# The ab product of a fused attention and two-MLP kernel as seven block products, with attention and the W3 w_out product in two stages through memory

### What does this kernel compute?

```python
def _attn_ref(q, k, v):            # (8, 8, 576, 64) each, in chunks of 64 keys
    scores = scale * np.matmul(q_c, k_c.transpose(0, 1, 2, 4, 3))
    scores = scores - np.max(scores, axis=-1, keepdims=True)
    attn = np.exp(scores)
    attn = attn / (np.sum(attn, axis=-1, keepdims=True) + 1e-09)
    out = np.matmul(attn, v_c)
    ...
def _moe_ref(x, w1, w2, w3, w_out):    # d_model 512, d_ff 1024
    a = x @ w1
    b = x @ w2
    h = a * b @ w3
    return (h @ w_out).astype(np.float32)
...
def _moe2_ref(x, w_in, w_out, alpha):  # d_model 512, d_ff 2048
    h = x @ w_in
    g = np.maximum(h, 0.0) + alpha * np.minimum(h, 0.0)
    return (g @ w_out).astype(np.float32)
...
    x = np.ascontiguousarray(attn_out.transpose(0, 2, 1, 3)).reshape(B * S, H * D)
    x = _moe_ref(x=x, **moe_kwargs)
    return _moe2_ref(x=x, **moe2_kwargs)
```

### What does the change do?

Phase A becomes two stages.

- Stage 1 makes a and b for a block of 1024 tokens (the last has 512) by seven block products for each f, on three banks a step, the steps overlapping in TensorE's order. Attention is done in couples of two pairs, one couple in two steps; x and its sums T1 to T4 are split into seven operands for each block. ab goes to memory.
- The operands of W1 and W2 need sums too (GpSimd): four are made in the prologue and four in the first steps; the odd ones are kept in memory and come back through a ring of two.
- The prologue holds the attention of four couples (two groups) and the scores of a fifth, where it held one group's; W3 w_out goes to memory.
- Stage 2 loads W3 w_out and ab, splits them, and makes y for nine groups one after the other.
- Phase B's arithmetic and order stay; places in SBUF, banks and some of its waits differ.

The core of the diff:

```diff
+    COUPLES = PAIRS * GROUPS // 2
+    PROLOGUE_COUPLES = 4
+    # places in the prologue, four to a step of the W3 w_out product
+    SCORES_AT = (2, 16, 30, 44, 58)
+    TRANSPOSE_AT = (11, 25, 39, 53)
+    ATTEND_AT = (14, 28, 42, 56)
...
-            def phase_a(t, par, with_attention):
-                def dense(b, which, f, ready):
-                    for k in range(KX):
-                        mm = product(bank[b][:, :], lambda e: wab[f][:, e, which, k, :],
-                                     lambda e: x[par][:, e, k, :], k == 0, k == KX - 1)
-                    mm.then_inc(ready, 1)
...
+            def a_product(s, j):
+                n, f = divmod(s, FA)
+                b = BANKS_A[s % 2][(0, 1, 2, 0, 1, 2, 1)[j]]
+                op = xop if n < LAST else xop_half
+                if f == 0:
+                    pe.wait_ge(xop_lo[j], n + 1)
...
+                for k in range(2):
+                    mm = product(bank[b][:, 0:width(n)], lambda e: wab_op(f)[:, e, W_OF[j], k, :],
+                                 lambda e: op[j][:, e, k, :], k == 0 and j not in (3, 6), k == 1, onto=j in (3, 6))
+                mm.then_inc(prod_done[j], 1)
+
+            for j in range(3):
+                a_product(0, j)
+            for s in range(A_STEPS):
+                follows = s + 1 < A_STEPS
+                if attend_in(s) is not None:
+                    transpose_probs(attend_in(s))
+                a_product(s, 3)
+                if follows:
+                    a_product(s + 1, 0)
+                a_product(s, 4)
+                a_product(s, 5)
+                if attend_in(s) is not None:
+                    attend(attend_in(s))
+                if follows:
+                    a_product(s + 1, 1)
+                a_product(s, 6)
+                if follows:
+                    a_product(s + 1, 2)
+                if scores_after(s) is not None:
+                    scores(scores_after(s))
...
+            for m in range(TILES):
+                contract(m)
...
+            def ab2(s):              # GpSimd
+                nc.gpsimd.tensor_tensor(w, w, ga_v[s % 2][:, 0:width(n)], ALU.mult).then_inc(ab2_made, 1)
...
+            a_u2(0)                  # VectorE
+            a_v(0)
+            for s in range(A_STEPS):
+                n, f = divmod(s, FA)
+                follows = s + 1 < A_STEPS
+                couple = softmax_in(s)
+                if couple is not None:
+                    for i in range(2):
+                        shift(2 * couple + i)      # row maximum, subtraction
+                if n and f == 0:
+                    x_lo(n, T3)
+                    x_lo(n, B22)
+                a_c22(s)
+                if n < LAST and f == FA - 1:
+                    x_lo(n + 1, T2)
+                if couple is not None:
+                    invert(2 * couple)             # row sum, reciprocal
+                a_c12(s)
+                if couple is not None:
+                    invert(2 * couple + 1)
+                if follows:
+                    a_u2(s + 1)
+                if n and f == 0:
+                    x_lo(n, T4)
+                if n < LAST and f == FA - 2:
+                    x_lo(n + 1, B11)
+                if n < LAST and f == FA - 1:
+                    x_lo(n + 1, T1)
+                a_c21(s)
+                ab1(s)
+                if follows:
+                    a_v(s + 1)
+                if n < LAST and f == FA - 1:
+                    x_lo(n + 1, B21)
+                if s in (2, 3, 4, 5):
+                    wab_split_lo(s + 2)
...
+            for m in range(4, TILES):
+                ab_lo(m)
```

More of the change, by code:

```diff
@@ L37, in attention_bilinear_prelu @@
     SCALE = 1.0 / 8.0
-    ROWS = 8
     W = 1024
+    HALF = TOK // 2
     RAW_SLOTS = 4
     W3T_SLOTS = 8
[L42 to L59, removed]
     AHEAD = 2
@@ L240, in _ @@
         @block.sync
         def _(sp):
[L242 to L256, removed]
@@ L270, in _, with load_raw @@
[L270 to L274, removed]
+            def load_raw(r):
+                if r >= RAW_SLOTS:
+                    sp.wait_ge(w_hi_ready, r - RAW_SLOTS + 1)
+                    sp.wait_ge(w_lo_ready, r - RAW_SLOTS + 1)
+                if r < FA:
+                    sp.dma_start(raw[slot(r)][:, :], w3t_wo[r]).then_inc(raw_loaded[slot(r)], 16)
+                else:
+                    sp.dma_start(raw[slot(r)][:, 0:TOK], w3t_rest[r - FA]).then_inc(raw_loaded[slot(r)], 16)
@@ L336, in load_g @@
                 sp.dma_start(g_raw[m % G_SLOTS][:, :, :], src).then_inc(g_loaded[m % G_SLOTS], 16)
-            load_y(0)
-            for i in range(PREP_EARLY + 3):
-                load_w(i)
+            load_raw(0)
+            load_qk(0)
+            load_raw(1)
+            load_v(0)
+            load_raw(2)
+            load_wab(0)
+            load_raw(3)
+            sp.dma_start(alpha_sb[:, :], alpha).then_inc(alpha_loaded, 16)
+            for s in range(2 * FA):
+                if s + RAW_SLOTS < 2 * FA:
+                    load_raw(s + RAW_SLOTS)
+                for c in range(PROLOGUE_COUPLES):
+                    if s == SCORES_AT[c] // 4 + 1:
+                        load_qk(c + 1)
+                    if s == ATTEND_AT[c] // 4 + 1:
+                        load_v(c + 1)
+                if s in (4, 8, 12):
+                    load_wab(s // 4)
+                    if s == 8:
+                        store_wab(1)
@@ new lines, in _ @@
+            load_qk(5)
+            store_wab(3)
+            for s in range(A_STEPS):
+                if s:
+                    store_ab(s - 1)
+                if s == 0:
+                    load_wab(4)
+                if s % 2 and 4 + (s + 1) // 2 < COUPLES:
+                    load_v(4 + (s + 1) // 2)
+                if s % 2 and 5 + (s + 1) // 2 < COUPLES:
+                    load_qk(5 + (s + 1) // 2)
+                if s == 2:
+                    load_wab(5)
+                if s == 3:
+                    load_wab(6)
+                if s == 4:
+                    store_wab(5)
+                    load_wab(7)
+                if s == 6:
+                    store_wab(7)
+                if s % 2 == 0 and s >= 6 and s + 3 < A_STEPS:
+                    load_ring(s + 3)
+                if s == FA * LAST + 1:
+                    for f in range(FA):
+                        load_w3o(f)
+                if s == FA * LAST + 2:
+                    for m in range(AB_RAW):
+                        load_ab(m)
@@ L341, in _ @@
+            store_ab(A_STEPS - 1)
+            for m in range(AB_RAW, TILES):
+                load_ab(m)
+                if m == 4 * FA:
+                    load_y(0)
+                if m == 6 * FA:
+                    load_w(0)
+                    load_w(1)
+                if m == 7 * FA + 2:
+                    load_w(2)
+                if m == 8 * FA + 2:
+                    load_w(3)
+            load_w(4)
+            load_w(5)
             for n in range(BLOCKS):
@@ L369, in _, with build @@
         def _(pool):
+            def build(c):
+                for i in range(2):
+                    n = 2 * c + i
+                    pool.wait_ge(qk_loaded[i], 16 * (c + 1))
+                    if c:
+                        pool.wait_ge(scores_ready, n - 1)
+                    for h in range(2):
+                        part = slice(D * h, D * h + D)
+                        nc.gpsimd.tensor_copy(
+                            k_bd[i][part, :, part],
+                            qk[i][part, 1, :].rearrange("p (c k) -> p c k", k=D),
+                        ).then_inc(diag_built, 1)
+                pool.wait_ge(diag_built, 4 * (c + 1))
@@ new lines, in wab_sums, with wab_split_lo @@
+            def wab_sums(f):
+                pool.wait_ge(wab_loaded, 16 * (f + 1))
+                if f == 4:
+                    pool.wait_ge(xop_lo[B22], 1)
+                    pool.wait_ge(xt2_made, 1)
+                elif f:
+                    pool.wait_ge(wab_lo, f)
+                rw = wab_raw[f // 4]
+                sums(rw[:, 0, :], rw[:, 1, :], wab_sum[f // 4], wab_summed, 4 * f)
+            def wab_split_lo(f):
+                pool.wait_ge(wab_hi, f + 1)
+                for dst, src in wab_parts(f):
+                    last = nc.gpsimd.tensor_tensor(dst[:, LO], src, dst[:, HI].bitcast(F32), ALU.subtract)
+                last.then_inc(wab_lo, 1)
@@ L395, in _ @@
-            for hp in range(PAIRS):
-                build(0, hp)
-            with pool.Fori(0, GROUPS - 1) as t:
-                for hp in range(PAIRS):
-                    build(t + 1, hp)
+            for i in range(2):
+                nc.gpsimd.memset(probs_t[i][:, :, :, :], 0.0).then_inc(probs_t_zeroed, 1)
+            pool.wait_ge(probs_t_zeroed, 2)
+            build(0)
+            for c in range(PROLOGUE_COUPLES):
+                wab_sums(c)
+                pool.wait_ge(wab_summed, 4 * c + 4)
+                build(c + 1)
+                wab_split_lo(c)
```

(251 more changed lines are left out.)

794 lines of the change are left out of this document (457 added, 337 removed).

### Where does the old version spend its time?

How to read it: one execution, slowest core, us unless ns; L and a number is a source line. 1 busy time by engine, 2 the same in 40 slices (tenths; PEclk the granted TensorE clock), 3 DMA queues, 4 the chain that set the end, 5 groups by cost and what they waited for, 6 DMA issues and landing times.

```text
span 1491.7 us, 18619 instructions
## 1 busy us (share of the span) xinstructions
PE 1468.0 (98%) x7488; PEld 1215.3 (81%) x7488; DVE 666.1 (45%) x959; ACT 408.9 (27%) x684; POOL 186.2 (12%) x174
## 2 busy tenths in 40 slices
PE   7999999999999999999999999999979999999998
PEld 6788888888888888888887888888968888888887
DVE  5553323232323333333235353534396665555660
ACT  4443232323222222323333121312122222222221
POOL 2010000010100000002673020201340000000000
PEclk9999999999999999999999999999999999999999
DMA  6421111111111111011244343433744333333320
GB/s 233 169 92 71 43 72 43 64 50 53 61 43 71 43 71 43 29 30 72 83 155 169 126 157 114 155 119 134 237 148 151 122 99 120 127 127 127 127 99 29
DMA packets 64143, 152.16 MB, mean 102 GB/s; under 512 B 6336, under 2 KB 10432, under 8 KB 62912
## 3 DMA queue, kind: packets, MB, share of 16 engines
q1 hardware_dynamic: 57584, 132.15, 25.8%
q10 hardware_dynamic: 6480, 18.88, 3.2%
HBM read 94.38 MB, written 56.62 MB: 101 GB/s over the span
## 4 chain that ended last, share of the span: by engine, by line
PE 91%; POOL 2%; DMA 2%; DVE 2%; ACT 1%; issue 1%; SPq 0%; ACTq 0%; DVEq 0%; POOLq 0%
PE bank L481 29%; PE bank L482 28%; PE bank L485 28%; PE bank L519 2%; PE bank L496 2%; POOL wop L454 1%; PE bank L507 1%; DMA g_dram<-gt 1%; DVE neg L1051 0%; ACT probs_t L707 0%; ACT wop L806 0%; DMA g_half<-gt 0%; DVE g_raw L1054 0%; DVE gt L1006 0%; DMA y_dram<-y_out 0%
## 5 line engine op out<-in xcount | busy, mean ns | idle before, releaser
L481 PE MATMUL bank<-wo,g_hl 128*128 128x512 f32 x576 | 224.9, 391 | 4.8 <-DVE gt L1006 2.6
L481 PE MATMUL bank<-x,wab 128*128 128x512 f32 x576 | 229.4, 398 | 0.0
L485 PE MATMUL bank<-wo,g_hl 128*128 128x512 f32 x576 | 224.6, 390 | 0.0
L482 PE MATMUL bank<-wo,g_hl 128*128 128x512 f32 x576 | 224.6, 390 | 0.0
L485 PE MATMUL bank<-x,wab 128*128 128x512 f32 x576 | 224.5, 390 | 0.0
L482 PE MATMUL bank<-x,wab 128*128 128x512 f32 x576 | 224.4, 390 | 0.0
L1006 DVE TENSOR_TENSOR gt<-bank,gt 128x512 f32<-128x512 f32 (+1 forms) x200 | 124.8, 635 | 182.3 <-PE bank L485 150.5
L481 PE MATMUL bank<-yop,wop 128*128 128x512 f32 x448 | 174.5, 390 | 2.1 <-ACT gt L826 1.5
L482 PE MATMUL bank<-yop,wop 128*128 128x512 f32 x448 | 174.3, 389 | 0.0
L485 PE MATMUL bank<-yop,wop 128*128 128x512 f32 x448 | 174.3, 389 | 0.0
L973 DVE TENSOR_TENSOR ab<-bank,a_sb 128x512 f32<-128x512 f32 x72 | 49.5, 688 | 272.1 <-PE bank L485 272.1
(11 more groups left out here) (88 smaller groups left out, 1875.4 us busy)
## 6 DMA issues: line engine op xcount, KB each, us to landing
g_dram<-gt SPq DMA_DIRECT2D x128, 256.0 KB, 2.4
g_raw<-g_dram SPq DMA_DIRECT2D x64, 512.0 KB, 4.1
stage<-qkv SPq DMA_DIRECT2D x36, 768.0 KB, 5.8
y_dram<-y_out ACTq DMA_DIRECT2D x9, 1024.0 KB, 3.9
yb<-y_dram SPq DMA_DIRECT2D x18, 512.0 KB, 6.4
out<-o_sb ACTq DMA_DIRECT2D x36, 256.0 KB, 4.2
raw<-w3t_wo SPq DMA_DIRECT2D x8, 512.0 KB, 6.3
raw<-w_ab SPq DMA_DIRECT2D x8, 512.0 KB, 3.6
```

The costliest lines, as they stand in the source:

```text
L481: nc.tensor.matmul(dst, stat(HI), mov(HI), start=first, stop=False, skip_group_check=onto)
L482: nc.tensor.matmul(dst, stat(LO), mov(HI), start=False, stop=False, skip_group_check=onto)
L485: return nc.tensor.matmul(dst, stat(HI), mov(LO), start=False, stop=last, skip_group_check=onto)
```

### How fast was the old version?

| what | value |
|---|---|
| time, median of 3 runs | 1494.03 us (1491.9 to 1495.13) |
| profiled execution, its own time | 1493.45 us |
| profiled execution, span of the core | 1491.7 us |
| TensorE (PE) busy | 1468.0 us, 98% of the span, 7488 matmuls |
| VectorE (DVE) busy | 666.1 us, 45% |
| ScalarE (ACT) busy | 408.9 us, 27% |
| GpSimd (POOL) busy | 186.2 us, 12% |
| DMA | 152.16 MB, mean 102 GB/s |
| granted TensorE clock | 0.999 of full speed |

### What was expected?

The prediction took TensorE to bound the kernel where the change acts: 1494 us, less 43.5 us of matmuls, plus 23.5 us of returning waits, gives 1474 us, range 1456 to 1491, with a 0.84 chance of being faster.

### What happened to the run time?

Slower: a run takes 2.3% more time than it did.

The changed kernel takes 1528.29 us (median of 4 runs, 1527.95 to 1529.21) where the kernel before takes 1493.96 us (median of 4): ratio 1.0232, 95% interval 1.0215 to 1.0250. It is slower by 34 us; the prediction said 20 us faster.

What follows compares the result with a forecast made beforehand.

Steps and rivals of the forecast that it cites:

- A matmul of 512 columns costs 0.227 us of issue, and 192 fewer save 43.5 us: ab product of eight groups: 1536 to 1344 matmuls, each priced at 0.227 us of issue, not its 0.39 us duration.
- The waits that come back are 23.5 us: Whole kernel: block borders 10 to 12 us, prologue 8 us, late transposes and new stage borders 3 us; 23.5 us added.
- Borders: the third to fifth product wait some 3 us, 10 to 12 us at four borders: Last step of a block: VectorE splits T2, T1, B21 among six bank operations and half a softmax; 10 to 12 us.
- A wait costs its length: Whole kernel: the sum added returning waits in plain microseconds, 23.5 us, and had no term for a falling clock.
- The half block costs as much as before, 42.8 us: Ninth group: from 192 matmuls (43.5 us) to 336 of 256 columns at 0.127 us each, 42.8 us; nothing gained.
- Prologue: 8 us: Prologue: a second group's attention and four weight operands, nine places (6 us) for eight 0.70 us passes and more; 8 us.
- the late transposes and both new stage borders: Late transposes and the borders of the two new stages: 3 us added.
- The rival: each overlapping step held by the couple's chain, 1522 us: Scores, softmax, GpSimd's scaling, transposes hold each of 40 overlapping steps 1.2 us longer, 48 us more; slower overall: chance 0.11.
- the forecast took 1.35: VectorE: one operand split takes 1.35 us, used to estimate the waits that come back.

### Why was the prediction wrong?

The kernel became slower by 34 us (ratio 1.0232, 1.0215 to 1.0250) because TensorE, which was full before, waits 49.5 us in the new ab stage and runs at half its clock after many of these waits. The waits alone are more than the 43.5 us of matmuls that were saved: in all some 78 us came back (43.5 + 34) where the forecast had 23.5. The two largest parts were isolated: four weight operands made in line in the first block (left out: 20.4 us less) and the renewal of the x operands at three of the four block borders (made in one column only: 23.1 us less). With both out the kernel took 1489.25 us, 0.9958 (0.9941 to 0.9975) of the kernel before. Point by point:

- *A matmul of 512 columns costs 0.227 us of issue, and 192 fewer save 43.5 us.* Right for steps without waits. Two steps with a couple of attention take 24.2 us; 84 matmuls of 0.2267 us and the couple's scores, transposes and outputs (1.90 + 0.80 + 1.90 us) make 23.6. So in these steps TensorE sets the pace.
- *The waits that come back are 23.5 us* (the forecast's own terms, 10 to 12, 8 and 3, make 21 to 23). This is the step that failed. The sum counted weight operands only in the prologue. The other four are made in the first steps of the ab stage, and it had no term for them. Their work would fit: with the same work placed one to two steps earlier the kernel took 1512.22 us, 16.1 less. They cost by their place: ScalarE and GpSimd stood 11.3 and 11.7 us before an operand not yet loaded, with the softmax behind it in their programs, and its exponentials started 7.5 us after their input was made (141.85 to 149.38 us).
- *Borders: the third to fifth product wait some 3 us, 10 to 12 us at four borders.* The mechanism was right in the main, the size was off: 23.1 us went when the renewal was cut at three. From one border to the next it is 106.0 us, 9.2 more than four couples of attention take in steps without waits (96.8), and each border has 6.4 to 6.5 us of waits, on the second to fourth and the seventh product. It isn't VectorE alone, as the forecast had it: with two splits moved forward in its program, two waits of 1.8 and 2.0 us fell to 0 and 0.4, the next operand waited 2.9 us for GpSimd's sum, and the kernel took 1527.23 us, unchanged within the interval.
- *A wait costs its length.* This was assumed and is wrong here. After many of the waits the granted clock falls and matmuls start 0.43 us apart instead of 0.227. The clock was 0.80 on average from 150 to 200 us; with the late operands left out it was 1.00. The Trainium skill has this in "TensorE: Matmul & The Clock Gate", section "HAM oscillation — how this bites in real kernels": a kernel whose matmuls pause for data falls back to the lower clock again and again. The trace agrees, 0.74 from 80 to 100 us and 0.80 from 150 to 200.
- *The half block costs as much as before, 42.8 us.* It took 58.2 us, some 4 of them for the last 18 matmuls of the block before. Of the rest, 7.1 us of the kernel's time were eight loads for the next stage, ahead of this stage's stores in one queue; spread over four steps they cost nothing visible.
- *Prologue: 8 us.* About right: TensorE waits 5.2 us in it apart from the start (4.1 for the softmax, 0.7 and 0.4 for copies). But the hand-over to the ab stage adds a wait of 6.8 us for T2, one of the operands of x, and the slow clock after it, where the forecast had 3 us for the late transposes and both new stage borders. That was read from the trace; no run isolates it.
- *The rival: each overlapping step held by the couple's chain, 1522 us.* Its time was near and its mechanism wrong: steps away from borders, from the late operands and from the half block show no waits.

The late operands and the renewal, left out one at a time, gave 20.4 and 23.1 us, together 43.5, and both at once 39.0. Some 3.5 of these 4.5 us can be placed: with the renewal alone left out the first block is already shorter, 120.7 us from its first ab product to its last scores (83.16 to 203.85) against 124.1 (82.74 to 206.88), and TensorE waits 2.2 us in it for the last late operand in place of 3.8, with fewer slow matmuls behind the wait. So this part stands in both single gains. Still open is what the start of the stage costs with its slow matmuls; no run leaves it out.

### What carries over to other kernels?

When a change takes matmuls from a full TensorE and pays with operands made by other engines, busy shares of those engines prove little. List, for each engine in program order, what stands behind an instruction that waits for a load, and look at the steps that are not periodic: the first block, each border, the last short block. Price a TensorE wait above its length, since the clock may fall after it. And keep the next stage's loads from standing ahead of this stage's stores in a queue.

### What did the runs show of the hardware?

Several short waits can cost clock too: at the second border of the changed kernel the four waits are 0.69, 1.82, 2.03 and 1.92 us long, yet after the fourth eight matmuls start 0.43 us apart (342.8 to 346.2 us), and the granted clock is 0.50 from 343 to 346. With the renewal of x left out two waits of 0.56 and 0.85 us stay at a border, and the clock stays at 1.00.

A VectorE split beside a GpSimd operation is much slower. In the changed kernel's timeline at the hand-over:

```profile
86.72 3.21 POOL L617 TENSOR_TENSOR xr<-xt,xr 128x1024 f32<-128x1024 f32 x1
...
87.81 3.21 DVE L1306 TENSOR_TENSOR xop<-xt,xop 128x1024 fp32r<-128x1024 f32 x1
...
90.94 1.21 DVE L1306 TENSOR_TENSOR xop<-xr,xop 128x1024 fp32r<-128x1024 f32 x1
```

The split takes 3.21 us beside GpSimd's sum and 1.21 us when GpSimd rests, and the sum itself 3.21 where 2.40 is usual. The slow split ends 1.09 us after the sum (89.93 to 91.02 us), about the time that it takes alone. At the three borders the splits of T2 and T4, with GpSimd at rest, take 1.21 to 1.23 us, and those of T1 and B21, beside GpSimd's work, 1.72 and 2.2. Over the kernel 24 splits of this size average 1.77 us where the forecast took 1.35. The Trainium skill says in "GPSIMD Engine Reference", section "1. Specifications", that GpSimd's SBUF interfaces are shared with VectorE, with contention when VectorE has two SBUF inputs. The split has two, and the trace agrees.
